# Norm phase of an attention, experts and gated-unit kernel: sigmoid table, one spread copy, weight group and output low parts in another order

**Profile.** How to read it: one execution, slowest core, us unless ns; L and a number is a source line. 1 busy time by engine, 2 the same in 40 slices (tenths; PEclk the granted TensorE clock), 3 DMA queues, 4 the chain that set the end, 5 groups by cost and what they waited for, 6 DMA issues and landing times.

```text
span 726.3 us, 14929 instructions
## 1 busy us (share of the span) xinstructions
PE 648.0 (89%) x6334; PEld 419.7 (58%) x6370; DVE 370.0 (51%) x655; ACT 293.2 (40%) x495; POOL 405.1 (56%) x235
## 2 busy tenths in 40 slices
PE   3799999999996059999999787999999999999997
PEld 1366666666665059999998663444444444444442
DVE  6888988988863545454555652323222222322221
ACT  1455655655563007665668814331121111121112
POOL 5477877876875599788989973623122111141112
PEclk8899999999999569999999789999999999999999
DMA  6995585675693364776788980000001000010001
GB/s 184 230 215 114 141 207 109 165 175 113 124 364 126 131 219 145 268 285 233 240 283 295 352 284 1 0 1 1 0 1 59 0 1 1 0 59 1 0 1 58
DMA packets 48627, 94.13 MB, mean 130 GB/s; under 512 B 18001, under 2 KB 22225, under 8 KB 47537
## 3 DMA queue, kind: packets, MB, share of 16 engines
q1 hardware_dynamic: 46640, 86.87, 40.1%
q0 software_dynamic: 1920, 6.31, 2.3%
HBM read 79.88 MB, written 6.30 MB: 119 GB/s over the span
## 4 chain that ended last, share of the span: by engine, by line
PE 74%; DVE 13%; POOL 4%; DMA 4%; issue 2%; ACT 2%; SPq 1%; POOLq 0%; DVEq 0%; ACTq 0%
PE psum L794 8%; PE psum L795 8%; PE psum L793 8%; PE psum L801 4%; PE psum L802 4%; PE psum L803 4%; PE psum L576 3%; PE psum L725 3%; PE psum L726 3%; PE psum L727 3%; PE psum L744 3%; PE psum L745 3%; PE psum L746 3%; PE psum L590 2%; DVE psum L1050 2%
## 5 line engine op out<-in xcount | busy, mean ns | idle before, releaser
L1379 POOL TENSOR_TENSOR s_lo<-sv,s_hi 128x512 bf16<-128x512 f32 x36 | 42.1, 1170 | 213.2 <-ACT s_hi L847 213.2
L1311 POOL TENSOR_TENSOR probs_lo<-probs 128x768 bf16<-128x768 f32 x80 | 118.7, 1491 | 59.6 <-ACT probs L885 59.3
L1340 POOL TENSOR_TENSOR low<-ring 128x4096 bf16<-128x4096 f32 x20 | 140.0, 7014 | 18.5 <-DMA ring<-in_moe_w 18.2
L885 ACT ACTIVATE probs<-psum 128x384 f32<-128x384 f32 x192 | 92.6, 490 | 71.9 <-PE psum L591 69.2
L794 PE MATMUL psum<-y,ring 128*128 128x512 bf16 x284 | 108.4, 382 | 4.7 <-DVE sv L1276 4.3
L795 PE MATMUL psum<-y,low 128*128 128x512 bf16 x282 | 107.6, 381 | 0.2
L793 PE MATMUL psum<-y,ring 128*128 128x512 bf16 x280 | 106.6, 381 | 0.3
L1268 DVE TENSOR_TENSOR gp<-psum,inv_at 128x512 f32<-128x512 f32 x36 | 24.9, 691 | 146.6 <-PE psum L795 145.9
L1050 DVE TENSOR_REDUCE psum<-psum 128x1 f32<-128x768 f32 x96 | 88.5, 959 | 14.8 <-PE psum L576 14.2
L969 ACT ACTIVATE sig<-gp 128x512 f32<-128x512 f32 x36 | 22.7, 630 | 136.7 <-DVE gp L1268 136.7
L610 PE MATMUL psum<-value,probs 128*128 128x73 bf16 x576 | 69.1, 199 | 2.8 <-POOL probs_lo L1311 2.1
(11 more groups left out here) (195 smaller groups left out, 1467.1 us busy)
## 6 DMA issues: line engine op xcount, KB each, us to landing
ring<-in_moe_w SPq DMA_DIRECT2D x20, 2048.0 KB, 8.5
pair_in<-in_qk SPq DMA_DIRECT2D x8, 1152.0 KB, 5.7
head<-in_qk SPq DMA_DIRECT2D x16, 384.0 KB
head<-in_qk SPq DMA_DIRECT2D x32, 192.0 KB, 5.6
head<-pair_in SPq DMA_DIRECT2D x32, 192.0 KB, 3.7
rows_in<-sorted_x SPq DMA_DIRECT2D x12, 257.0 KB, 4.8
value<-in_v SPq DMA_DIRECT2D x16, 192.0 KB, 6.3
ring<-in_moe_w_gate SPq DMA_DIRECT2D x4, 768.0 KB, 11.5
```

Source lines behind the costliest of these rows:

```text
L885: nc.scalar.activation(probs[h % 2][:, t, half * HALF:(half + 1) * HALF], bank(ST_BANK + n % 2)[:, 0:HALF], ACT.Exp, scale=SCALE).then_inc ...
L1311: G.tensor_tensor(probs_lo[par][:, t, :], probs[par][:, t, :], probs_up[par][:, t, :], ALU.subtract)\
L1340: G.tensor_tensor(low[k % RING][:, :], ring[k % RING][:, :], upper[k % RING][:, :, 1], ALU.subtract)\
```

**Old kernel.**

| what | us |
|---|---|
| median of 3 runs | 728.89 (728.7 to 730.12) |
| the profiled execution, its own time | 728.08 |
| its span, first to last instruction | 726.3 |
| PE busy in the span | 648.0 (89%) |
| first product of the norm on PE | 419.26 |
| first spread on PE | 434.90 |
| first product with `w_out` on PE | 453.88 |
| PE idle between the spreads and step 2 | 4.3 |

**Computes.**

```python
def _moe2_ref(x, w_gate, w_val, w_out, rms_g):     # x 1536 x 512, d_ff 1536
    rms = np.sqrt(np.mean(x * x, axis=-1, keepdims=True) + 1e-06)
    xn = x / rms * rms_g
    g = xn @ w_gate
    silu = g * (1.0 / (1.0 + np.exp(-g)))
    val = xn @ w_val
    return (silu * val @ w_out).astype(np.float32)
```

**Modification.** The changed kernel computes the same. Six things differ:

- ACT scales group 1 ahead of the root, not behind step 0.
- Behind the root stands a sigmoid of `mean` into a tile that nobody reads (`unused`), and with it the load of the sigmoid table.
- ACT copies spread 0 alone ahead of the first sigmoid; spreads 1 and 2 are copied behind the sigmoid of step 1.
- POOL splits group 1 right behind group 0, ahead of `w_out`.
- `wo_lo` is made in twelve pieces: three ahead of the steps, the others one behind each `s_lo`, each with its count of `wo_split`, for which `project(n)` waits. Between the three pieces and the steps POOL waits for `diag_ready` 3.
- Groups 2 and 3 are scaled and split behind steps 2 and 5, no longer behind steps 3 and 6.

```diff
+SPLIT_AT = [2, 5]
+OUT_AHEAD = 3
...
             def project(n):
                 if n == 0:
-                    pe.wait_ge(wo_split, 1)
                     pe.wait_ge(inv_ready, ROUNDS)
+                if n < KF2:
+                    pe.wait_ge(wo_split, n + 1)
...
             take_output_block(BLOCKS - 1)
+            scale_group(1)
             act.wait_ge(mean_ready, 1)
             nc.scalar.activation(root[:, :], mean[:, :], ACT.Sqrt).then_inc(root_ready, 1)
-            for c in range(ROUNDS):
+            nc.scalar.activation(unused[:, :], mean[:, :], ACT.Sigmoid)
+            def take_spread(c):
                 act.wait_ge(spread_ready, c + 1)
                 copy(inv_at[:, c, :], bank([7, 4, 5][c])).then_inc(inv_ready, 1)
+            take_spread(0)
...
                 nc.scalar.activation(sig[n % 2][:, :], gp[n % 2][:, :], ACT.Sigmoid).then_inc(sig_ready, 1)
+                if n == 1:
+                    for c in range(1, ROUNDS):
+                        take_spread(c)
...
-                if n < KF2 - GF and n % GF == 0:
-                    scale_group(n // GF + 1)
+                if n in SPLIT_AT:
+                    scale_group(SPLIT_AT.index(n) + 2)
...
+            def split_out(f):
+                G.tensor_tensor(wo_lo[:, f, :], wo[:, f, :], wo_up[:, f, :, 1], ALU.subtract).then_inc(wo_split, 1)
             split_group(0)
+            split_group(1)
             pool.wait_ge(wo_loaded, 16)
             pool.wait_ge(y_ready, KD * (BLOCKS - 1))
-            G.tensor_tensor(wo_lo[:, :, :], wo[:, :, :], wo_up[:, :, :, 1], ALU.subtract).then_inc(wo_split, 1)
+            for f in range(OUT_AHEAD):
+                split_out(f)
+            pool.wait_ge(diag_ready, ROUNDS)
...
                 G.tensor_tensor(s_lo[n % 3][:, :], sv[n % 2][:, :], s_hi[n % 3][:, :], ALU.subtract).then_inc(slo_ready, 1)
-                if n < KF2 - GF and n % GF == 0:
-                    split_group(n // GF + 1)
+                if n + OUT_AHEAD < KF2:
+                    split_out(n + OUT_AHEAD)
+                if n in SPLIT_AT:
+                    split_group(SPLIT_AT.index(n) + 2)
```

More of the change, by code:

```diff
@@ L214, in build @@
         inv_at = sb("inv_at", [P, ROUNDS, GROUP], F32, at)
+        unused = sb("unused", [P, TT], F32, at)
         assert at[0] <= nc.sbuf_usable_end, at
```

**Estimate beforehand.** PE was taken to bound the kernel, busy 89%. Removing the hole and slow clock gives 5.93 us, the later diagonal costs 2.0, so 3.9 less: 728.89 to 725.0 us. Range 722.7 to 727.3.

**After the run.** About level: a run takes 0.42% less time than it did.

| kernel | median, us | ratio to the kernel before | 95% interval |
|---|---|---|---|
| before, 7 runs | 729.75 | | |
| changed, 7 runs | 726.13 | 0.9958 | 0.9945 to 0.9971 |
| changed, measured again beside the last experiments, 12 runs | 726.75 (before: 728.51) | 0.9970 | 0.9954 to 0.9987 |

By the ratios the change is a gain of 0.42% or 3.1 us in the first measurement, of 0.30% or 2.2 us in the second. The ratios are not the quotients of the medians shown: the medians lie 3.6 and 1.8 us apart. The forecast was 3.9 us, 725.0 against 728.89; the time lies in the range.

The account below looks back on a forecast made before the run.

Parts of the forecast that it names:

- The hole that goes: PE's wait ahead of step 2 for `sv` of step 0: claimed to vanish whole, 4.3 us plus about 1.6 of clock.
- the sum: From spread 0 to the first product with `w_out`: 5.93 us to be had, less 2.0 for a later diagonal, 3.9 gained.
- the turns: In the norm chain, each DVE instruction with two SBUF inputs waits for one POOL piece; first diagonal 2.0 us later.
- The landing: Group 1's second half was to land at 425.9 us, so ACT's scaling would start at 426.0.
- The walk: Instruction-by-instruction timing of DVE's norm chain against POOL's seven pieces: first diagonal at 436.85 us, 2.0 later than before.
- The Trainium skill's rule: A `tensor_scalar` between SBUF tiles may also block beside POOL: first diagonal another 0.4 us later, 725.4 us.
- the likeliest case: DVE and POOL take turns in the norm chain as timed: 3.9 us gained, 725.0 us; chance 0.55.
- The rival: The new hole ahead of spread 0 lowers PE's clock, costing 1.6 to 1.8 us: 726.7 us; chance 0.18.
- the clock case: Behind the new hole ahead of spread 0 the clock falls: 726.7 us, 727.3 with a somewhat late landing; chance 0.18.
- POOL done early or no turns: In the norm chain DVE keeps its turn or POOL finishes early: whole gain, 722.7 to 723.0 us; chance 0.16.
- The wait only moves: PE would wait instead ahead of `project(0)`, or much longer ahead of the spread: about 728.5 us; chance 0.06.
- Slower: Group 1 lands late, at 431.3 us or after, and holds ACT's root: about 730.5 us; chance 0.05.

Follow-up runs that it names:

- e1: The changed kernel with POOL waiting for the three diagonals ahead of the split of group 1, not behind three pieces of `wo_lo`; 722.58 us, ratio 0.9910.
- e3: The kernel before with only the spread copies reordered: one ahead of the first sigmoid, two behind the sigmoid of step 1; 723.40 us, ratio 0.9916.
- e5: The changed kernel with the norm chain's intermediates held in PSUM, the orders of ACT and POOL kept; 722.78 us, ratio 0.9912.
- e7: The changed kernel with group 1 scaled and split behind step 0, as in the kernel before; 722.65 us, ratio 0.9907.
- e4: The kernel before with only the sigmoid table load moved, by an unused sigmoid right behind the root; 726.49 us, ratio 0.9955.
- e2: The changed kernel with six pieces of `wo_lo` ahead of the steps, not three; 729.65 us, ratio 1.0005.
- e6: The changed kernel with two pieces of `wo_lo` ahead of the steps, not three; 725.68 us, ratio 0.9948.
- e9: The changed kernel measured again, unchanged, against the kernel before; 726.75 us, ratio 0.9970.

**Why the prediction was right.**

**The hole that goes.** The 4.3 us for `sv` went whole, and with it the slow clock behind it. With no hole left the stretch is 16.43 us, 6.5 less than before; the sum had 5.93, and up to 6.2 for a chain that never waits. Of the 0.6 between, 0.5 is spread 0, which starts 3.49 us behind the last reduction in e1 and 3.99 before, and 0.1 the time from there to the first product with `w_out`, 447.71 - 434.77 = 12.94 in e1 against the 13.05 of the sum. Shown by e1, e3, e5 and e7.

**What brings it.** The prediction credited the new order of ACT as a whole. By e3 the spread copy alone is enough, and once it is moved the table load is hidden where it stood before. By e4 the table load alone takes 1.6 us from the hole.

**Group 1 and the turns.** The landing was as written (426.7 in an execution that ran 0.74 us late at this point, so 426.0 on the clock of before), and so were the price of the pieces (3.04 for three, 1.04 each) and the number of turns, five. Which instructions take them was not. The walk had L1252 (L1265 in the changed kernel), the TENSOR_SCALAR, run free, and it waited out a piece, 0.96 us. The later ones moved on by one piece each, so L1258 (L1271 here), which the prediction named as a sign, met no piece and took 0.17. The delay of the first diagonal was to be 2.0 us; measured it is 6.18 - 3.94 = 2.24. By the trace two more instructions, 0.4 us, stand behind the last piece, and POOL was done some 0.2 us sooner than walked (436.46 - 0.74 = 435.7, not 435.9). The Trainium skill's rule ("SBUF — State Buffer", Who interferes with whom), set beside the walk with 0.4 us, was the better one, and the rows of the changed kernel and of e2 now show it.

**The clock.** This is the term that was wrong in size, and here the likeliest case did not come true. The rival had 0.18, on the strength of one hole of 2.1 us in the attention behind which the clock stayed; the sum had nothing for it. In both profiled executions of the changed kernel the clock fell, at 1.7 us each. So the true account of the first one is 6.5 of gain, less 2.7 for the later diagonal against a free one of e1 (437.88 - 431.65 = 6.23 against 434.77 - 431.28 = 3.49 us to the spread), less 1.7 for the clock: 2.1 us, against 2.0 measured. In the terms of the sum it is 3.93, plus 0.1 for the 12.94, less 0.24 for the delay, less 1.7. Over many executions the gain comes to 2.2 to 3.1. The forecast of 3.9 was too high mostly by this term. That the time lay in the range is owed to the clock case, which the range took in, as much as to the walk.

**The rivals.** "POOL done early or no turns" fell with the rows above. "The wait only moves" is what e2 makes of it: with three more pieces nothing is won. "Slower" did not come; the landing was within 0.1 us of the one before.

**Open.** What decides whether the clock falls. Behind holes of 2.0 us (e6) and 2.3 us (e9) it fell, behind one of 2.7 us in another place (e4) it did not, each in one profiled execution. The length of a hole alone does not tell. In how many executions of the changed kernel it fell isn't shown either. The ratio of 0.9958 is better than a stretch 2.0 us shorter would make it (0.9973), which fits executions with the clock up, but no trace shows one.

**What to carry to other kernels.**

Work moved to an idle engine is not free where it runs beside another engine's short critical chain: look at the operands of that chain. Here twelve columns waited for pieces of hundreds, five times. Either let the idle engine wait until the chain is through, or keep the chain's small intermediates in PSUM. And test the parts of a bundle alone: the order of two copies was worth more than the bundle.

**What the runs showed of the hardware.**

- DVE and POOL alternate, instruction by instruction, where DVE reads two inputs from SBUF and both have work queued: in the changed kernel and e2 a 12-column TENSOR_TENSOR beside POOL took 0.38 to 1.48 us rather than 0.17. In the changed kernel each ended within 0.03 us of the end of a POOL piece, as worked out from POOL's rows.
- A TENSOR_SCALAR from SBUF to SBUF does so too (0.96 us in the changed kernel and in e2), and a reduction (0.69 us beside POOL and without it), a reciprocal (0.23) and instructions with an input in PSUM (0.17 to 0.18 in e5) do not.
- Ten matmuls of no use, 2.2 us of work where the engine would have waited, saved 1.7 us in the profiled execution: the granted clock stayed at 1.00, where it was 0.50 without them.
